# A long convolution with a feed-forward layer: filter made in the first transform's layout, kept in SBUF and interleaved with u

## The chip, the cores and the metric

The kernel runs on one core of a Trainium2 chip. The time is device microseconds from start to end of one execution; of several runs the median counts. The profile shows one execution, instruction by instruction: TensorE (PE, with its weight loads as PEld), VectorE (DVE), ScalarE (ACT), GpSimd (POOL) and SyncE (SP), which issues all DMAs here.

## The reference, cut to what matters

```python
batch, seq, d_model = (2, 12480, 128)      # filter_order 64, d_ff 2048
h_mlp = np.maximum(pos_emb @ w1, 0.0) @ w2
h_filt = h_mlp * np.exp(-0.01 * pos)[:, None]
u = x * v
L = 2 * S
Uf = np.fft.rfft(u, n=L, axis=1)
Hf = np.fft.rfft(h_filt, n=L, axis=0)
y = np.fft.irfft(Uf * Hf[None, :, :], n=L, axis=1)[:, :S, :]
x = (x * y).reshape(B * S, D)
h = x @ w_in
g = np.maximum(h, 0.0) + alpha * np.minimum(h, 0.0)
out = g @ w_out
```

There are 256 signals u (2 batches by 128 channels) and 128 filter signals h, each of 12480 samples, convolved by way of Fourier transforms. The result, gated by x, goes through a layer of 2048 hidden units.

## The kernel before

A signal is a matrix of 98 rows by 128 columns (sample = row x 128 + column). The work has four stages, one after the other, written out by hand for each engine and tied by semaphores.

**Filter.** Fourteen chunks, each of 448 positions of either half of the sequence. TensorE makes the hidden layer (`r_ps`, from `pos` and `w1d`), ScalarE the relu (`rb`), TensorE the output (`h_ps`, two products with `w2d`, channels on the partitions), VectorE multiplies by the window into `ho`, and SyncE stores it to `hT` in HBM. Two waits end the stage: TensorE waits for all windows, SyncE and ScalarE for all stores.

**First transform.** Signals go in groups of four (`G`), 64 groups of u, then 32 of h. For a u group SyncE loads x and v (`xvb`, four buffers), VectorE multiplies them (`gate_in`, into `ub`, two buffers). For an h group the signals are loaded back from `hT` into `xvb`, two groups a load. TensorE multiplies each signal by `d1` into `a_ps` (four buffers of PSUM), with the signal as the stationary matrix; an fp32 matmul shows as two instructions. ScalarE keeps 28 of the 46 pairs of frequencies in `A` (L636). VectorE copies the 18 others (L755) into `sp_sb`, which is stored to `spill` in HBM: a chunk is 12 groups, `sp_sb` has two buffers, six DMAs (pieces) store a chunk. VectorE runs through `stage` of group g and then `gate_in` of group g + 2.

**Second transform.** For each of 91 frequencies k, ScalarE and VectorE split `A` in a high and a low part (`Ah`, `Al`), TensorE multiplies by `fm` (twelve products into `x_ps`), the u part is multiplied by the filter part (`H`, `P1`, `P2`, `Y`), transformed back (`b_ps`) and stored to `bd`. Between k = 21 and k = 63 the spilled pairs are loaded back into freed rows of `A` (`reload`), and the weights of the last stage are loaded and split.

**Feed-forward.** 64 tiles of 390 columns: last transform and gate by x, hidden layer (`f_ps`), activation, output (`o_ps`).

The order of the DMAs is that in which SyncE's code stands, one queue; each issue waits in line behind the one before. Its main loop before:

```python
for gi in range(NGR):
    if gi + 4 < UGR:
        load_x(gi + 4)
...
    if gi >= ST1 and gi % 2:
        store_spilled(sp, gi // ST1 - 1, gi % ST1 // 2)
```

Memory of the stages overlaps: `sp_sb` lies where the second transform has `P1`, `P2`, `Y` and `Bs`, and the feed-forward part's weights and buffers lie in rows of `A` that are done.

Of the kernel before, what the change touches and what calls it, by code (L numbers as in the profile page):

```python
# [12 lines left out]
FO = 64  # L13
F = 2048
# [7 lines left out]
CG = 4  # L22
NCK = D // (G * CG)
CW = G * CG * 3
ST1 = CG * 3
NGR = NSIG // G
UGR = NU // G
PAIRS = (K1 + 1) // 2
# [11 lines left out]
CH = 448  # L40
NCH = SP_ // 2 // CH
# [20 lines left out]
def build(nc, dft2, posT, w1, w2, winj, wins, xv, dft1, idft2, dft3, xg, w_in, w_out, alpha, out):  # L62
    hT = nc.dram_tensor("hT", (D, SP_), F32, kind="Internal").ap()
# [4 lines left out]
    with ctx:  # L68
# [12 lines left out]

        with ExitStack() as c:
            w1d = sb(c, "w1d", [128, 128])
            w2d = sb(c, "w2d", [128, 2, D])
            winj_sb = sb(c, "winj_sb", [128, CH])
            wins_sb = sb(c, "wins_sb", [128, 2 * NCH])
            pos = sb(c, "pos", [128, 4, CH])
            rb = sb(c, "rb", [128, 2, CH])
            table_sb = sb(c, "table_sb", [128, 1])
            ho = sb(c, "ho", [128, 4, 2, CH])  # L90
            r_ps = pb(c, "r_ps", [128, 2, 512])
            h_ps = pb(c, "h_ps", [128, 2, 2, 512])

        with ExitStack() as c:

            A = sb(c, "A", [128, KEPT * NCK * 4 * CW])
            d1 = sb(c, "d1", [ROWS, NP])
            im = sb(c, "im", [128, 128])
            with ExitStack() as c1:
                xvb = sb(c1, "xvb", [ROWS, 4, G, 2, N2])  # L100
                ub = sb(c1, "ub", [ROWS, 2, G, N2])
                a_ps = pb(c1, "a_ps", [128, 4, G, 256])
                sp_sb = sb(c1, "sp_sb", [128, 2, SPILLED * 4, CW])

# [8 lines left out]
            Bs = sb(c, "Bs", [128, 2, 2, NU])  # L113
            x_ps = pb(c, "x_ps", [128, 2, 2, 512])
            b_ps = pb(c, "b_ps", [128, 2, 2, NU])

        with ExitStack() as c:


            with ExitStack() as c0:  # L120
                w1s = sb(c0, "w1s", [128, F])
                w2s = sb(c0, "w2s", [128, FC, D])
            w1l = sb(c, "w1l", [128, F], F32R)
            w2l = sb(c, "w2l", [128, FC, D], F32R)
            al = sb(c, "al", [128, FC])
            oma = sb(c, "oma", [128, FC])
            w1h = sb(c, "w1h", [128, F], F32R)
            w2h = sb(c, "w2h", [128, FC, D], F32R)
            d3 = sb(c, "d3", [K1, D3S, GN, 2, ROWS])
            xgb = sb(c, "xgb", [128, 2, T])  # L130
            pq = sb(c, "pq", [K1, RINGS, 2, 2, 2, D])
            bb = sb(c, "bb", [K1, RINGS, 2, 2, 2, D])
# [73 lines left out]
        def uses(n):  # L206

            return n + 1
# [737 lines left out]
```

## Time and profile before

| | |
|---|---|
| median of three runs | 1744.56 us (1734.68 to 1745.34) |
| the profiled execution | 1741.24 us, of it 1739.4 us from first to last instruction |
| busy of the span | PE 96%, PEld 92%, DVE 77%, ACT 68%, POOL 28% |
| mean granted TensorE clock | 0.984 of full speed |
| DMA | 180.63 MB, HBM read 121.69 MB and written 57.21 MB |

The shares are means over stages that have different limits; the page's strip of the span in 40 slices shows it: DMA is at 6 to 9 tenths in the first eleven slices, and at 1 or 2 after. PE busy time is modelled for its ends, so a full slice does not say that TensorE could do no more.

### The profile page before, as it was taken

To read this page: it belongs to the slowest core of one execution; us is meant where nothing else is said; L and a number is where in the kernel's file an instruction comes from. 1 tells how busy PE (TensorE), PEld (TensorE's weight loads), DVE (VectorE), ACT (ScalarE), POOL (GpSimd) and SP (SyncE) were. 2 spreads that over 40 slices of the span, in tenths; PEclk is the share of its full clock that TensorE was granted. 3 is DMA by queue.
4 is the path that set the end of the run, shared out by engine and by line. 5 is a ranking of instruction groups with operands and counts; after the bars stand their busy time and mean duration, and the time that the engine had idled before them with its cause. 6 is when DMAs were issued, how large, how long until landed. Compare 5 with 4: busy or idle time off the path is not lost.

```text
span 1739.4 us, 26657 instructions
## 1 busy us (share of the span) xinstructions
PE 1675.0 (96%) x9294; PEld 1597.1 (92%) x9294; DVE 1341.6 (77%) x2120; ACT 1185.2 (68%) x2263; POOL 484.5 (28%) x263
## 2 busy tenths in 40 slices
PE   7887899999969999999999999999999999999998
PEld 3677878888859999999999999999999999999998
DVE  3654289999957887888788788878878887888786
ACT  2222366777747777777777777777777777777776
POOL 0000000000003333344333334434333343443333
PEclk9989899999989999999999999999999999999999
DMA  7888667998641111111211111121111112111200
GB/s 239 275 280 262 206 188 220 304 296 260 181 143 40 46 43 52 52 43 43 67 43 43 51 53 43 43 64 47 43 48 56 43 43 61 50 43 43 61 19 15
DMA packets 162624, 180.63 MB, mean 104 GB/s; under 512 B 10658, under 2 KB 134492, under 8 KB 162492
## 3 DMA queue, kind: packets, MB, share of 16 engines
q1 hardware_dynamic: 162492, 178.94, 34.3%
q8 instruction: 74, 1.21, 0.3%
q14 instruction: 58, 0.48, 0.1%
HBM read 121.69 MB, written 57.21 MB: 103 GB/s over the span
## 4 chain that ended last, share of the span: by engine, by line
PE 90%; DMA 4%; DVE 2%; issue 1%; ACT 1%; SPq 1%; POOL 0%; POOLq 0%; DVEq 0%; ACTq 0%
PE o_ps L596 11%; PE f_ps L584 11%; PE f_ps L586 11%; PE f_ps L585 10%; PE o_ps L598 10%; PE o_ps L597 10%; PE a_ps L522 5%; PE b_ps L554 4%; PE x_ps L529 4%; PE x_ps L530 4%; PE x_ps L531 3%; PE y_ps L575 3%; PE y_ps L574 3%; DMA spill<-sp_sb 2%; DVE ub L745 1%
## 5 line engine op out<-in xcount | busy, mean ns | idle before, releaser
L841 DVE SCALAR_TENSOR_TENSOR gf<-ng,oma,f_ps 128x390 f32<-128x390 f32 x1024 | 617.5, 619 | 188.4 <-ACT ng L696 166.2
L474 POOL TENSOR_TENSOR gl<-gf,gh 128x780 fp32r<-128x780 f32 x256 | 483.6, 1889 | 885.7 <-ACT gh L700 885.7
L696 ACT ACTIVATE ng<-f_ps 128x390 f32<-128x390 f32 x1024 | 502.0, 490 | 255.4 <-PE f_ps L586 248.0
L700 ACT ACTIVATE gh<-gf 128x780 fp32r<-128x780 f32 x512 | 438.6, 857 | 39.7 <-DVE gf L841 39.6
L596 PE MATMUL o_ps<-gh,w2h 128*128 128x390 f32 x1024 | 358.9, 350 | 1.9 <-POOL gl L474 1.9
L584 PE MATMUL f_ps<-zh,w1h 128*128 128x390 f32 x1024 | 356.1, 348 | 1.9 <-DVE zl L831 1.9
L586 PE MATMUL f_ps<-zh,w1l 128*128 128x390 f32 x1024 | 350.8, 343 | 0.0
L598 PE MATMUL o_ps<-gh,w2l 128*128 128x390 f32 x1024 | 349.2, 341 | 0.0
L585 PE MATMUL f_ps<-zl,w1h 128*128 128x390 f32 x1024 | 348.7, 341 | 0.0
L597 PE MATMUL o_ps<-gl,w2h 128*128 128x390 f32 x1024 | 345.8, 338 | 0.0
L846 DVE TENSOR_TENSOR gl<-gf,gh 128x780 fp32r<-128x780 f32 x256 | 248.9, 972 | 46.4 <-ACT gh L700 38.6
L597 PEld LDWEIGHTS o_ps<-gl,w2h 128*128 128x128 f32 x1024 | 196.2, 192 | 0.0
L584 PEld LDWEIGHTS f_ps<-zh,w1h 128*128 128x128 f32 x1024 | 193.1, 189 | 2.1 <-issue 2.1
L596 PEld LDWEIGHTS o_ps<-gh,w2h 128*128 128x128 f32 x1024 | 192.2, 188 | 2.7 <-POOL gl L474 2.5
L585 PEld LDWEIGHTS f_ps<-zl,w1h 128*128 128x128 f32 x1024 | 192.6, 188 | 0.0
L586 PEld LDWEIGHTS f_ps<-zh,w1l 128*128 128x128 f32 x1024 | 192.1, 188 | 0.0
L598 PEld LDWEIGHTS o_ps<-gh,w2l 128*128 128x128 f32 x1024 | 192.1, 188 | 0.0
L636 ACT ACTIVATE A<-a_ps 128x448 f32<-128x448 f32 x96 | 52.1, 543 | 126.5 <-PE a_ps L522 119.7
L781 DVE TENSOR_TENSOR P<-x_ps,H 128x512 f32<-128x512 f32 x182 | 116.9, 683 | 19.0 <-ACT H L665 18.8
L529 PE MATMUL x_ps<-Ah,fm 128*128 128x384 f32 x273 | 123.0, 451 | 4.4 <-DVE Al L763 4.4
L522 PE MATMUL a_ps<-d,ub 98*128 98x184 f32 x512 | 96.9, 344 | 25.4 <-DVE ub L745 25.2
L522 PEld LDWEIGHTS a_ps<-d,ub 98*128 98x128 f32 x512 | 85.6, 202 | 37.0 <-DVE ub L745 33.8
(57 smaller groups left out, 1852.0 us busy)
## 6 DMA issues: line engine op xcount, KB each, us to landing
xvb<-in_xv SPq DMA_DIRECT2D x64, 392.0 KB
fm<-dft SPq DMA_DIRECT2D x91, 256.0 KB, 3.2
bd<-Bs SPq DMA_DIRECT2D x91, 256.0 KB, 3.6
pq<-bd SPq DMA_DIRECT2D x124, 182.0 KB
spill<-sp_sb SPq DMA_DIRECT2D x48, 288.0 KB, 5.6
A<-spill SPq DMA_DIRECT2D x36, 384.0 KB, 5.3
xgb<-in_xg SPq DMA_DIRECT2D x64, 195.0 KB, 2.9
out<-ob SPq DMA_DIRECT2D x64, 195.0 KB, 2.1
```

The source lines that it names most:

```text
L474: pool.tensor_tensor(gl[:, p % GP, :, 0:W], gf[:, p % FP, :, 0:W], gh[:, p % GP, :, 0:W].bitcast(F32), ALU.subtract).then_inc(gl_pool, 1)
L522: mm = pe.matmul(a_ps[:, p, j, 0:NP], signals_in[:, j, :], d1[:, :], start=True, stop=True)
L584: pe.matmul(ps, w1h[:, w], high, start=True, stop=False)
L585: pe.matmul(ps, w1h[:, w], low, start=False, stop=False)
L586: pe.matmul(ps, w1l[:, w], high, start=False, stop=True).then_inc(f_ready, 1)
L596: pe.matmul(ps, w2h[:, j, :], high, start=(j == 0), stop=False)
L597: pe.matmul(ps, w2h[:, j, :], low, start=False, stop=False)
L598: mm = pe.matmul(ps, w2l[:, j, :], high, start=False, stop=(j == FC - 1))
L696: act.activation(ng[:, q % NR, 0:W], f_ps[:, q % FR, 0:W], ACT.Relu, scale=-1.0).then_inc(ng_ready, 1)
L700: act.activation(gh[:, p % GP, :, 0:W], gf[:, p % FP, :, 0:W], ACT.Copy).then_inc(gh_ready, 1)
L841: dve.scalar_tensor_tensor(gf[:, p % FP, q % 2, 0:W], ng[:, q % NR, 0:W], oma[:, j:j + 1], f_ps[:, q % FR, 0:W], ALU.mult, ALU.add).then_i ...
L846: dve.tensor_tensor(gl[:, p % GP, :, 0:W], gf[:, p % FP, :, 0:W], gh[:, p % GP, :, 0:W].bitcast(F32), ALU.subtract).then_inc(gl_dve, 1)
```

## The change

The filter's positions are put in another order: a tile has 8 columns of the signal matrix by all 98 rows, 16 tiles. Now `rb` is the stationary matrix and `w2d` the moving one, so the output comes with the 98 rows on the partitions, two columns by 128 channels in a product of 256 columns. VectorE multiplies by the window and writes to `h_sb` (98 partitions, channel, column), from which TensorE's first transform reads an h group without a load. `hT`, its stores, its loads and the waits for them are gone. `filter_window` works on PSUM tiles `h_ps` and, for the second half of a tile, the third buffer of `a_ps`.

The order of the groups is the list `SEQ`: 20 groups of u, then h and u in turn (32 of each), then 12 of u. The first 16 groups of u each follow a filter tile. Signals are in 12 chunks of 32 (8 groups; before 8 chunks of 48), each of u or of h alone, and `sp_sb` has three buffers. The pieces of a chunk are issued four to nine groups after its last group. `a_ps` has three buffers (two in the first 20 groups), `xvb` five. `A` is laid out by chunk first, then by pair, and the buffers of the feed-forward part are placed anew in it; what that part computes, and in which order, is as before.

```diff
-CG = 4
-NCK = D // (G * CG)
-CW = G * CG * 3
-ST1 = CG * 3
+NCK = 12
+CW = NSIG // NCK
+ST1 = CW // G
 NGR = NSIG // G
 UGR = NU // G
+HGR = NH // G
+XB = 5
+ALONE = 20
+SEQ = [("u", n) for n in range(ALONE)]
+SEQ += [(kind, n + (ALONE if kind == "u" else 0)) for n in range(HGR) for kind in ("h", "u")]
+SEQ += [("u", n) for n in range(ALONE + HGR, UGR)]
...
-CH = 448
-NCH = SP_ // 2 // CH
+TOK = 8
+TILES = N2 // TOK
+PW = TOK // 2 * ROWS
...
-    hT = nc.dram_tensor("hT", (D, SP_), F32, kind="Internal").ap()
...
-        SP_STORED = NCK // 2 * PIECES * 16
+        NA = 2 * ALONE + 0
+        SP_STORED = NCK // 3 * PIECES * 16
+        U_AT = [i for i in range(NGR) if SEQ[i][0] == "u"]
+        H_AT = [i for i in range(NGR) if SEQ[i][0] == "h"]
...
+        CHUNKS_BEGUN = sorted(range(NCK), key=lambda c: [chunk_of(i) for i in range(NGR)].index(c))
+        LAST_OF = {c: max(i for i in range(NGR) if chunk_of(i) == c) for c in range(NCK)}
...
+        def psum_of(i):
+
+            return i % 2 if i < ALONE else (i - ALONE) % 3
+
+        def psum_before(i):
+
+            return max((k for k in range(i) if psum_of(k) == psum_of(i)), default=None)
...
-            n = SPILLED // PIECES
-            eng.wait_ge(s_evac, (c + 1) * ST1)
-            eng.dma_start(spill[c, :, piece * n:(piece + 1) * n, :],
-                          sp_sb[:, c % 2, piece * n * 4:(piece + 1) * n * 4, :]
-                          .rearrange("q (s k) j -> q s (k j)", s=n)).then_inc(sp_stored[c % 2], 16)
+            n, e = SPILLED // PIECES, staged(c) % 3
+            eng.wait_ge(s_evac, LAST_OF[c] + 1)
+            eng.dma_start(spill[place(c), :, piece * n:(piece + 1) * n, :],
+                          sp_sb[:, e, piece * n * 4:(piece + 1) * n * 4, :]
...
+            rows = slice(2 * (k % 2), 2 * (k % 2) + 2)
+            return A[:, :, slot_of(k), rows, :].rearrange("q c k j -> q k c j")
...
             return x[:, k % 2, :, :].rearrange("q r (c j) -> q r c j", c=NCK)
+
+        def signals(x):
...
             def load_x(u):
-                if u >= 4:
-                    sp.wait_ge(u_ready, u - 3)
-                sp.dma_start(xvb[:, u % 4, :, :, :], xv[u]).then_inc(xv_loaded[u % 4], 16)
+                if u >= XB:
+                    sp.wait_ge(u_ready, u - XB + 1)
+                e = (u + 1) % XB
...
-                store_h(c, c % 4, c // 4)
...
-            def load_h(m):
-
-                if m < 4:
-                    sp.wait_ge(u_ready, UGR - 3 + m)
-                else:
-                    sp.wait_ge(a_ready, UGR + 2 * (m - 3))
-                sp.dma_start(xvb[:, m % 4, :, :, :].rearrange("a g t b -> a (g t) b"),
-                             hT[2 * G * m:2 * G * (m + 1), :].rearrange("j (a b) -> a j b", a=ROWS))\
-                  .then_inc(h_loaded[m % 4], 16)
...
+
+            for i in range(NGR):
+                kind, n = SEQ[i]
+                if kind == "u" and n + XB < UGR:
+                    load_x(n + XB)
+                if i + 4 < TILES:
+                    load_pos(i + 4)
+                if i == NGR - 3:
+                    sp.wait_ge(u_ready, UGR - 3)
                     for k in range(TABLES):
                         load_mats(k)
-
+                for c in range(NCK):
+                    if LAST_OF[c] + 4 <= i < LAST_OF[c] + 4 + PIECES:
+                        store_spilled(sp, c, i - LAST_OF[c] - 4)
+            for c in range(NCK):
+                for piece in range(PIECES):
...
+
+            def filter_back(m, part):
+
+                ps = h_ps[0:ROWS, :] if part == 0 else a_ps[0:ROWS, 2, 0:2, :].rearrange("a g n -> a (g n)")
+                pe.wait_ge(relu_done, m + 1)
+                if m:
+                    pe.wait_ge(hwin_done, 2 * m - 1 + part)
+                for i in range(2):
+                    at = (2 * part + i) * ROWS
+                    mm = pe.matmul(ps[:, i * 256:(i + 1) * 256], rb[:, m % 2, at:at + ROWS],
+                                   w2d[:, :, :].rearrange("o f d -> o (f d)"), start=True, stop=True)
+                mm.then_inc(h_ready, 1)
+
+            def first_transform(i):
+
+                kind, n = SEQ[i]
+                if kind == "u":
+                    pe.wait_ge(u_ready, n + 1)
+                    signals_in = ub[:, n % 2, :, :]
+                else:
+                    pe.wait_ge(hwin_done, 2 * TILES)
+                    signals_in = h_sb[:, n * G:(n + 1) * G, :]
+                if psum_before(i) is not None:
+                    pe.wait_ge(s_evac, psum_before(i) + 1)
+                for j in range(G):
+                    mm = pe.matmul(a_ps[:, psum_of(i), j, 0:NP], signals_in[:, j, :], d1[:, :], start=True, stop=True)
+                mm.then_inc(a_ready, 1)
...
+                filter_back(m, 0)
+                if m + 1 < TILES:
+                    filter_hidden(m + 1)
+                filter_back(m, 1)
+                first_transform(m)
+            for i in range(TILES, NGR):
+                first_transform(i)
...
+            def keep(i):
+                g = SEQ[i][1] % ST1
+                act.wait_ge(a_ready, i + 1)
+                act.activation(A[:, place(chunk_of(i)), :, :, g * G:(g + 1) * G].rearrange("q s k j -> q (s k) j"),
+                               a_ps[:, psum_of(i), :, 0:KEPT * 4].rearrange("q j k -> q k j"),
                                ACT.Copy).then_inc(a_evac, 1)
...
+            def filter_window(m, part):
+                ps = h_ps[0:ROWS, :] if part == 0 else a_ps[0:ROWS, 2, 0:2, :].rearrange("a g n -> a (g n)")
+                dve.wait_ge(h_ready, 2 * m + part + 1)
+                n = TOK // 2
+                spot = slice((2 * m + part) * n, (2 * m + part + 1) * n)
+                dve.scalar_tensor_tensor(
+                    h_sb[:, :, spot], ps.rearrange("a (n d) -> a d n", n=n), wina[:, 0:1],
+                    winb[:, spot].unsqueeze(1).broadcast_to([ROWS, D, n]), ALU.mult, ALU.mult).then_inc(hwin_done, 1)
+
...
+                e = (u + 1) % XB
+                dve.wait_ge(xv_loaded[e], 16 * ((u + 1) // XB + (1 if e else 0)))
                 if u >= 2:
-                    dve.wait_ge(a_ready, u - 1)
-                dve.tensor_tensor(ub[:, u % 2, :, :], xvb[:, u % 4, :, 0, :], xvb[:, u % 4, :, 1, :],
+                    dve.wait_ge(a_ready, U_AT[u - 2] + 1)
+                dve.tensor_tensor(ub[:, u % 2, :, :], xvb[:, e, :, 0, :], xvb[:, e, :, 1, :],
                                   ALU.mult).then_inc(u_ready, 1)
 
...
+            def stage_spilled(i):
+                c, g = chunk_of(i), SEQ[i][1] % ST1
+                n = staged(c)
+                dve.wait_ge(a_evac, i + 1)
+                if n >= 3 and g == 0:
+                    dve.wait_ge(sp_stored[n % 3], n // 3 * PIECES * 16)
+                dve.tensor_copy(sp_sb[:, n % 3, :, g * G:(g + 1) * G],
+                                a_ps[:, psum_of(i), :, KEPT * 4:NP].rearrange("q j k -> q k j")).then_inc(s_evac, 1)
+
+            gate_in(0)
+            for m in range(TILES):
+                filter_window(m, 0)
+                gate_in(m + 1)
+                filter_window(m, 1)
+                stage_spilled(m)
+            for i in range(TILES, NGR):
+                kind, n = SEQ[i]
+                if kind == "u" and n + 1 < UGR:
+                    gate_in(n + 1)
+                stage_spilled(i)
```

VectorE, from the end of the filter stage before: four windows, then copy and gate in turn (`ho` window, `ub` gate, `sp_sb` spill copy).

```order
L735 SCALAR_TENSOR_TENSOR ho<-h_ps,wins_sb,winj_sb 128x448 x4
L745 TENSOR_TENSOR ub<-xvb 98x512 x2
L755 COPY sp_sb<-a_ps 128x72x4
L745 TENSOR_TENSOR ub<-xvb 98x512
L755 COPY sp_sb<-a_ps 128x72x4
```

VectorE now, at the end of the tile passes and the start of the groups in turn (L726 is the window, L735 the gate, L744 the spill copy).

```order
L726 SCALAR_TENSOR_TENSOR h_sb<-h_ps,wina,winb 98x128x4
L735 TENSOR_TENSOR ub<-xvb 98x512
L726 SCALAR_TENSOR_TENSOR h_sb<-a_ps,wina,winb 98x128x4
L744 COPY sp_sb<-a_ps 128x72x4
L735 TENSOR_TENSOR ub<-xvb 98x512
L744 COPY sp_sb<-a_ps 128x72x4
L735 TENSOR_TENSOR ub<-xvb 98x512
L744 COPY sp_sb<-a_ps 128x72x4
L735 TENSOR_TENSOR ub<-xvb 98x512
L744 COPY sp_sb<-a_ps 128x72x4
L735 TENSOR_TENSOR ub<-xvb 98x512
L744 COPY sp_sb<-a_ps 128x72x4 x2
```

A pass has two windows, a gate and a copy; where h and u alternate, there is one gate to two copies.

TensorE now, in the passes: the two halves of a tile, the next tile's hidden layer between them, then a transform group of u.

```order
L484 MATMUL h_ps<-w2d,rb 98x256 x2
L474 MATMUL r_ps<-pos,w1d 128x392
L484 MATMUL a_ps<-w2d,rb 98x256 x2
L500 MATMUL a_ps<-d,ub 128x184 x4
L484 MATMUL h_ps<-w2d,rb 98x256 x2
L474 MATMUL r_ps<-pos,w1d 128x392
```

Before, TensorE ran all filter products and then all transform groups:

```order
L493 MATMUL h_ps<-rb,w2d 128x448 x4
L522 MATMUL a_ps<-d,ub 128x184 x256
L522 MATMUL a_ps<-d,xvb 128x184 x128
```

SyncE now, in the groups h and u in turn: spill pieces of 192 KB, two to a load for six groups, then fewer. Before it issued one piece of 288 KB after every two loads, all through the stage.

```order
L318 DMA xvb<-in_xv 98x1024
L267 DMA spill<-sp_sb 128x384 x2
L318 DMA xvb<-in_xv 98x1024
L267 DMA spill<-sp_sb 128x384
L318 DMA xvb<-in_xv 98x1024
L267 DMA spill<-sp_sb 128x384 x2
L318 DMA xvb<-in_xv 98x1024
```

The pieces now come in bursts, each with its chunk.

## Rows read from the trace of the kernel before

**Rows 1.** Busy time by stretch: us, busy (x instructions) per engine, clock, DMA share, GB/s

```profile
46.00:177.00 131.00, 107.06 (x574) 96.25 (x575) 70.44 (x135) 38.54 (x71) 0.00 (x0) 0.93 0.86 272
177.00:221.00 44.00, 36.76 (x196) 35.97 (x194) 11.07 (x26) 13.88 (x26) 0.00 (x0) 0.84 0.68 209
290.00:420.00 130.00, 129.11 (x612) 106.69 (x611) 119.71 (x184) 93.05 (x229) 0.20 (x1) 1.00 0.99 301
520.00:1739.00 1219.00, 1214.60 (x7128) 1213.70 (x7127) 980.06 (x1524) 922.40 (x1655) 483.17 (x256) 1.00 0.16 46
```

**Rows 2.** The chain of waits: start us, us, what

```profile
21.20 1.50 PE h_ps L493 x4
22.70 0.75 PE r_ps L485 x2
...
50.50 1.53 PE a_ps L522 x8
...
52.05 0.55 ACT A L636
...
53.00 0.69 DVE ub L745
...
53.73 1.53 PE a_ps L522 x8
...
84.79 5.98 DMA spill<-sp_sb
...
153.57 6.77 DMA spill<-sp_sb
```

**Rows 3.** Timeline: start, us, engine, line, what, idle before

```profile
10.58 0.20 ACT L621 ACTIVATE table_sb<-winj_sb 128x1 f32<-128x1 f32 x1 [8.42 <-DMA wins_sb<-in_wins]
11.50 3.30 PE L493 MATMUL h_ps<-rb,w2d 128*128 128x448 f32 x4 [4.09 <-ACT rb L627]
...
175.82 6.71 PE L522 MATMUL a_ps<-d,xvb 98*128 98x184 f32 x42
...
188.45 0.54 ACT L636 ACTIVATE A<-a_ps 128x448 f32<-128x448 f32 x1 [5.34 <-PE a_ps L522]
...
220.12 0.54 ACT L636 ACTIVATE A<-a_ps 128x448 f32<-128x448 f32 x1 [0.70 <-PE a_ps L522]
222.68 0.51 PE L529 MATMUL x_ps<-Ah,fm 128*128 128x384 f32 x1 [2.59 <-DVE Al L763]
```

**Rows 4.** Waits, 76 to 350 us: total us, times, longest

```profile
DVE sp_sb L755 <- DMA spill<-sp_sb: 25.6, 6, 6.5
```

**Rows 5.** Durations ns min/median/max by line; last, the page's group of L841

```profile
L755 DVE COPY sp_sb<-a_ps x96: 446/457/459, 49.4 to 220.7; 128x288 f32<-128x288 f32 x96
L735 DVE SCALAR_TENSOR_TENSOR ho<-h_ps,wins_sb,winj_sb x28: 673/679/685, 15.1 to 45.1; 128x448 f32<-128x448 f32 x28
L745 DVE TENSOR_TENSOR ub<-xvb x64: 679/681/693, 45.7 to 161.8; 98x512 f32<-98x512 f32 x64
L763 DVE TENSOR_TENSOR Al<-A,Ah x91: 943/947/957, 221.6 to 488.6; 128x768 fp32r<-128x768 f32 x91
...
L841 DVE SCALAR_TENSOR_TENSOR gf<-ng,oma,f_ps 128x390 f32<-128x390 f32 x1024 | 617.5, 619 | 188.4 <-ACT ng L696 166.2
```

**Rows 6.** DMA queue, 95 to 160 and 440 to 490 us: packets, MB, share

```profile
q1 hardware_dynamic: 6833, 18.52, 88.2%
...
q1 hardware_dynamic: 11260, 8.45, 61.5%
```

**Rows 7.** DMA issues of the page: times, KB, us to landing

```profile
xvb<-in_xv SPq DMA_DIRECT2D x64, 392.0 KB
spill<-sp_sb SPq DMA_DIRECT2D x48, 288.0 KB, 5.6
```

**Rows 8.** The chain of waits in the second transform

```profile
388.04 0.86 PE b_ps L554 x2
...
404.02 0.86 PE b_ps L554 x2
```

## Prediction before the run

> **What bounds the kernel now.** I first cut the span into its stages by the table of busy time per stretch [rows 1]. There is a filter stage up to 46 us, the first transform of u up to 177 us, that of the filter up to 221 us, the second transform (frequencies k) up to 498 us, and from 520 us the feed-forward part. In that last stage TensorE is busy 1214.60 of 1219 us. The change leaves its instructions, shapes and order alone, so 1219 us stay. What is to be won lies before 221 us. The second transform runs on TensorE too (129.11 of 130 us between 290 and 420 us), but there the DMA share is 0.99. So the edit has to be followed in two places: what it gives before 221 us, and what it may cost in a stretch whose queues are full.
>
> The chain of waits tells what holds the first stage [rows 2]. In the filter stage the chain is TensorE's own: two products h_ps of 448 columns in 1.50 us, one r_ps in 0.75 us, per chunk 2.25 us, fourteen chunks. In the u groups the pattern repeats every two groups: matmuls 1.53, keep A 0.55, the copy to sp_sb begun, the gate product ub 0.69, next matmuls; the starts 50.50 and 53.73 are 3.24 us apart, and so it goes on, so 1.62 us a group. TensorE alone would need less: in the filter's groups, where no gate is in the ring, 42 matmul instructions take 6.71 us [rows 3], 0.156 each, so 1.25 us for the eight of a group. On top come waits for the spill at each chunk's start, where VectorE wants a buffer of sp_sb that is still being stored: 25.6 us in six waits, the longest 6.5 [rows 4]. Between the chain's spill rows at 84.79 and 153.57 lie 36 groups, 1.91 us each, hence 0.29 x 12 = 3.5 us per chunk over 1.62. One such wait also brings TensorE down to its 1.2 GHz level: after 185.02 the next keep comes 5.34 us later [rows 3], and the stretch 177 to 221 us has a granted clock of 0.84.
>
> **The change part by part.** I build the new stage from rows and compare its end with 220.12 us, where the last keep starts [rows 3].
>
> Start. The relu waited for winj and wins until 10.58 us [rows 3], and the first h_ps product ran at 11.50 us. Two loads are still waited for, but the wide one (224 KB) is now 49 KB, and only one pos load is queued beside it; d1, tenth issue and behind one xvb load, is waited for too. I take 10 us (bounds 9 and 11.5). The first products ran at half clock (four instructions in 3.30 us against 1.50 later). One tile pass begins so: add 2. TensorE gets going in full at 12.
>
> Tile passes, 16. Each has one r_ps of 392 columns and four h products of 256 columns, each in two instructions, and one transform group. At 0.375 us per 448 columns [rows 2] that is 2 x 0.328 + 8 x 0.214 + 1.25 = 3.62 us, 57.9 in all. Do the other engines hide? VectorE has two window products of 512 elements. No row has that shape. The window row has 679 ns for 448 elements, the gate 681 ns for 512 from SBUF [rows 5]. The same operation takes 619 ns for 390 elements, so 60 ns for 58 more, 1.03 ns each: 679 + 64 x 1.03 = 745 ns. Pass: 2 x 0.745 + 0.681 + 0.457 = 2.63, under 3.62. If that cover went, each microsecond over 3.62 would cost 16. ScalarE has 0.54 + 0.54. Loads are 401 + 201 KB, 166 GB/s against 285 measured. So 12 + 57.9 = 69.9.
>
> Four more u groups with two PSUM buffers: the ring of gate and keep as before, 4 x 1.62 = 6.5, to 76.4.
>
> 64 groups in turn filter, u. A filter group needs no gate, so the gate ring spans four groups instead of two, 5.0 us of TensorE against 3.24 of ring: TensorE is the later one, at 1.25 us, 79.7 in all. Three PSUM buffers: from the end of a group to its buffer free is keep 0.55, perhaps a gate 0.68, copy 0.46 us, 1.7 together, while TensorE needs 2.5 for the next two. Demand on DMA: 32 xvb loads of 401 KB and 46 spill pieces of 197 KB, 21.9 MB in 80 us, 274 GB/s. Between 95 and 160 us 18.52 MB moved in 65 us at a share of 88.2% [rows 6], 323 GB/s if full. It fits, at 85%. What is late next is the spill buffer. By the order of issues, a chunk's sixth piece goes out nine groups after its last group. For three chunks (groups 36, 52, 68) that is where the next user of the buffer begins. SyncE runs some three groups ahead, so the store has 4 us, and landing took 5.6 us [rows 7]; of 1.6 us late, PSUM covers most. For the other six chunks two or more groups are between. I charge 4 us in all: 160.1.
>
> Twelve u groups alone, 12 x 1.62 = 19.4. Here 6.2 MB (seven xvb, twelve pieces, four fm) meet 19.4 us, 320 GB/s, the full rate: plus 1. The stage ends at 180.5, 39.6 us earlier.
>
> Gone are the 14 stores to hT, the 16 loads from it and the wait between. They cost nothing of their own beyond the stage that I have built anew: that lies within the 39.6.
>
> Second transform. ScalarE and VectorE read A in 12 runs per row. The subtraction took 943 to 957 ns over all k, for KEPT rows in one run and for reloaded ones in eight [rows 5]: nothing. The reload keeps its bytes, but its runs fall from 768 to 512 bytes: 36 loads of 128 x 4 runs, 18,432 packets, become 27,648. Two stretches give a price: 6833 packets with 18.52 MB took 917 us of the 16 engines together, 11260 with 8.45 MB took 492 [rows 6]. Solved, a packet costs 9 ns and a KB 46 ns. 9216 more packets: 83 us over 16 engines, 5.2 us of a stretch that is full. Bounds: 0, if slack between the stores takes it (the chain shows little of them now); 5.2 if all lands on the path. Today the chain shows one such stall, 388.04 to 404.02 for five k of 2.94, 1.3 us too long [rows 8]. I take 3. The spill's own runs fall from 2304 to 1536 bytes, 3072 packets more, 1.7 us of DMA time inside the 85%.
>
> The Trainium skill, "DMA: Bandwidth & Descriptors" (Specifications), gives 512 B as the smallest transfer at line rate. By it the new reload is just not penalised, and this term would be 0 and the time 3 us less. The solved rows show a price per packet at every size, so I keep 3.
>
> Sum: 1741.24 (the profiled run, span 1739.4 and 1.8 around it) - 39.6 + 3 = 1704.6. The median of the runs shown, 1744.56, lies 3.3 higher; that moves the forecast to **1708 us**.
>
> **The rivals.** (a) The three near chunk starts stall in full: 3 x 3.5 in place of 4, and after each stall a group or two at half clock, 1.25 us each. That is 10.3 us more, time 1718. For it: pieces issue in bursts of six along with the loads, at 317 GB/s while they last. Against: three buffers for two. (b) The interleaved groups don't reach 1.25: the ring of 1.62 persists because the gate stands behind the copy on VectorE, or the DMA mean is 285 and not 323 with bunching. 64 x 0.37 = 24 us, so 1732. Against it stand the filter's groups today. This is the case in which the change does not do what it says. (c) The reload's packets each cost what they do now, 9 + 0.75 x 46 = 44 ns: 9216 x 44 / 16 = 25 us on the full stretch, 1730. The near-linear price speaks against. (d) Window products slow for their layout, reading PSUM at a stride of 128 elements and writing runs of four. If doubled to 1.49 us a pass takes 4.1 on VectorE, 0.5 x 16 = 8, hence 1716. Against it: the copy to sp_sb also reads across and writes runs of four, 457 ns for 288 elements, 160 over 1.03 each, where the gate has 154 [rows 5]. [...] (e) The time does not move: all nine later chunk starts cost the 3.5 us of now: 31.5 in place of 4, gain 9, 1735. (f) Slower: the same place, a higher price. A chunk is now 8 groups and not 12, so there are nine starts that can wait for a spill buffer where six waited. The change loses once a start costs (36.6 + 4) / 9 = 4.5 us. At the longest wait seen, 6.5, it is 58.5, in place of 4: 1762. Against it, the store now has nine groups of time at least.
>
> **How the numbers follow.** Forecast (1700 to 1714) 0.50; better than that, to 1694, where stalls and reload cost nothing and the start is at 9 us, 0.12; (a) 0.14; (b) 0.08; (c) 0.04; (d) 0.05; (e) 0.04; (f) 0.03. The range 1694 to 1728 takes in the first two, (a), (d) and the milder half of (b) and (c). This kernel's runs tell 1% (17 us) from no change. Faster by more than that: all but (e), (f) and half of (b) and (c), 0.87; same 0.10; slower 0.03, which is (f).
>
> **What would show it.** The first x_ps matmul starts near 183 us instead of 222.68 [rows 3]; passes are 3.6 us apart; the interleaved groups 1.25 us; window products near 745 ns; VectorE's waits for the spill under 10 us; the second transform 3 us longer than now, with stalls only between k = 21 and 63; the rest 1219 us. I am wrong if the interleaved groups stand at 1.6 or more, if the clock falls below 0.9 before the second transform, or if the window takes over 1.2 us.

## The result and the profile after

The changed kernel takes 1693.4 us (median of four runs, 1689.11 to 1698.54), the one before 1740.7 us (median of four). The ratio is 0.9731, 95% interval 0.9684 to 0.9778: 47 us less. The forecast was 1708, range 1694 to 1728. The sign and most of the size came as said, but the time lies 0.6 us under the range. The profiled execution took 1695.27 us (span 1693.5); the rest of this section compares its span with that of before, 45.9 us longer.

The table of busy time by stretch, of the changed kernel, answers to [rows 1]. Its stretches are those of the new timeline: tile passes, groups in turn, last groups of u, two parts of the second transform, feed-forward.

```profile
0.00:70.00 70.00, 61.56 (x286) 49.05 (x287) 39.05 (x64) 17.48 (x33) 0.66 (x6) 1.00 0.65 185
77.00:160.00 83.00, 78.67 (x478) 77.49 (x477) 43.73 (x88) 32.55 (x60) 0.00 (x0) 0.96 0.81 246
160.00:180.00 20.00, 17.62 (x106) 16.15 (x105) 13.28 (x26) 7.10 (x14) 0.00 (x0) 1.00 0.93 297
180.00:250.00 70.00, 66.01 (x325) 56.05 (x324) 61.31 (x91) 46.83 (x111) 0.00 (x0) 1.00 0.66 196
250.00:380.00 130.00, 127.27 (x601) 104.56 (x600) 117.36 (x179) 90.72 (x224) 0.61 (x1) 1.00 0.99 293
480.00:1693.00 1213.00, 1207.82 (x7149) 1206.32 (x7148) 979.20 (x1532) 932.79 (x1663) 482.53 (x256) 1.00 0.16 47
```

In the first stage the granted clock is now 0.96 to 1.00, where before had 0.84 and 0.93. Where each stage ends has to be read elsewhere, from the rows of single lines, with the first and the last start of their instructions (durations min/median/max before them). Here the keep into A, the inverse product b_ps and the last transform y_ps, of the changed kernel:

```profile
L622 ACT ACTIVATE A<-a_ps x96: 543/543/546, 16.8 to 185.2; 128x448 f32<-128x448 f32 x96
L546 PE MATMUL b_ps<-Y,im x182: 592/592/697, 195.2 to 461.5; 128*128 128x512 f32 x182
L566 PE MATMUL y_ps<-d,bb x504: 248/275/504, 473.0 to 1656.1; 91*128 91x98 f32 x84, 91*128 91x97 f32 x84
```

and the same lines of the kernel before, of which only the first stage's end stood in [rows 3]:

```profile
L554 PE MATMUL b_ps<-Y,im x182: 592/592/697, 231.8 to 495.6; 128*128 128x512 f32 x182
L574 PE MATMUL y_ps<-d,bb x504: 247/275/502, 506.8 to 1702.9; 91*128 91x98 f32 x84, 91*128 91x97 f32 x84
```

So the last keep starts 34.9 us earlier (220.1 to 185.2). From there to the first y_ps it is 287.8 us where it was 286.7: 1.1 back. From the first y_ps to the end it is 1220.5 us where it was 1232.6: 12.1 us less, in a part whose instructions and order did not change. With 34.9 gained, 1.1 lost and 12.1 gained, the three add up to 45.9.

The chain of waits shows the tile passes, one after the other at 3.63 us, TensorE's own:

```profile
10.11 2.00 PE h_ps L484 x4
12.11 1.31 PE r_ps L474 x2
13.42 1.71 PE a_ps L484 x4
15.12 1.64 PE a_ps L500 x8
16.76 0.86 PE h_ps L484 x4
17.62 0.66 PE r_ps L474 x2
18.28 0.86 PE a_ps L484 x4
19.14 1.25 PE a_ps L500 x8
20.39 0.86 PE h_ps L484 x4
```

and, later in the stage, what stands between long stretches of matmuls:

```profile
75.59 19.19 PE a_ps L500 x120
94.81 0.55 ACT A L622
95.38 0.47 DVE sp_sb L744
95.85 0.18 SPq L267
96.07 4.80 DMA spill<-sp_sb
101.03 0.32 issue
101.34 0.69 DVE ub L735
102.08 20.32 PE a_ps L500 x128
...
166.17 1.53 PE a_ps L500 x8
167.72 0.55 ACT A L622
168.33 0.34 issue
168.67 0.69 DVE ub L735
169.41 1.53 PE a_ps L500 x8
```

In the groups in turn a chunk's last piece lands at 100.9, the copy that waited for it runs, and only behind it on VectorE the gate product that TensorE wants. In the last groups the old ring is back, 3.24 us for two groups, as in [rows 2]. The durations of the window answer to [rows 5], the waits of the stage (0 to 180 us) to [rows 4]:

```profile
L726 DVE SCALAR_TENSOR_TENSOR h_sb<-h_ps,wina,winb x16: 741/742/751, 12.1 to 68.6; 98x512 f32<-98x512 f32 x16
L726 DVE SCALAR_TENSOR_TENSOR h_sb<-a_ps,wina,winb x16: 745/751/752, 15.2 to 69.9; 98x512 f32<-98x512 f32 x16
```

```profile
PE a_ps L500 <- DVE ub L735: 7.7, 10, 1.7
DVE sp_sb L744 <- DMA spill<-sp_sb: 7.0, 3, 3.1
```

The second row counts one wait too few. These are the first copies into a buffer of `sp_sb` for the groups numbered 36, 52 and 68 (from 0), where the prediction had a chunk's buffer come free late:

```profile
100.97 0.46 DVE L744 COPY sp_sb<-a_ps 128x288 f32<-128x288 f32 x1 [2.64 <-DMA spill<-sp_sb]
123.02 0.46 DVE L744 COPY sp_sb<-a_ps 128x288 f32<-128x288 f32 x1 [3.29 <-ACT A L622]
146.43 0.46 DVE L744 COPY sp_sb<-a_ps 128x288 f32<-128x288 f32 x1 [3.08 <-DMA spill<-sp_sb]
```

The profile puts the middle one down to a keep, but the keep of its own group had ended at 120.5, and the only other thing that this copy waits for is the store of its buffer. So this was a wait for the store too. Counted from the end of their own keeps, the three copies came 1.9, 2.5 and 2.3 us late. TensorE, at the second of them:

```profile
120.98 1.41 PE L500 MATMUL a_ps<-d,h_sb 98*128 98x184 f32 x8
124.12 2.00 PE L500 MATMUL a_ps<-d,ub 98*128 98x184 f32 x8 [1.73 <-DVE ub L735]
125.91 2.65 PE L500 MATMUL a_ps<-d,h_sb 98*128 98x184 f32 x8
128.37 1.44 PE L500 MATMUL a_ps<-d,ub 98*128 98x184 f32 x8
```

Group starts are 1.25 us apart where nothing waits. Here one group comes 1.9 us late, and the one behind it takes 2.46 us: TensorE is at the lower of its two clock levels (granted 0.83 between 119 and 129 us).

### The profile page after: what moved, and what is told of

Read it like the earlier page. It is cut to its first block, busy times and chain, and to the rows that moved or that the text cites. A ratio compares the mean times of both kernels' runs of the same rounds, so it can differ in the third digit from the quotient of the medians.

```text
span 1693.5 us, 26688 instructions
## 1 busy us (share of the span) xinstructions
PE 1651.2 (98%) x9370; PEld 1586.5 (94%) x9370; DVE 1340.7 (79%) x2124; ACT 1191.4 (70%) x2265; POOL 483.8 (29%) x263
## 4 chain that ended last, share of the span: by engine, by line
PE 93%; DMA 2%; DVE 2%; issue 1%; ACT 1%; SPq 0%; POOL 0%; POOLq 0%; ACTq 0%; DVEq 0%
PE f_ps L576 11%; PE f_ps L578 11%; PE o_ps L588 11%; PE o_ps L590 11%; PE f_ps L577 10%; PE o_ps L589 10%; PE a_ps L500 6%; PE b_ps L546 4%; PE x_ps L521 3%; PE y_ps L567 3%; PE y_ps L566 3%; PE x_ps L522 3%; PE x_ps L523 3%; DMA bd<-Bs 1%; PE h_ps L484 1%
## 5 line engine op out<-in xcount | busy, mean ns | idle before, releaser
L576 PE MATMUL f_ps<-zh,wa 128*128 128x390 f32 x1024 | 355.0, 347 | 1.9 <-DVE zl L829 1.9
L588 PE MATMUL o_ps<-gh,wa 128*128 128x390 f32 x1024 | 349.2, 341 | 2.1 <-POOL gl L464 2.1
L578 PE MATMUL f_ps<-zh,wa 128*128 128x390 f32 x1024 | 348.5, 340 | 0.0
L590 PE MATMUL o_ps<-gh,wa 128*128 128x390 f32 x1024 | 348.1, 340 | 0.0
L577 PE MATMUL f_ps<-zl,wa 128*128 128x390 f32 x1024 | 347.1, 339 | 0.0
L589 PE MATMUL o_ps<-gl,wa 128*128 128x390 f32 x1024 | 346.8, 339 | 0.0
L577 PEld LDWEIGHTS f_ps<-zl,wa 128*128 128x128 f32 x1024 | 194.8, 190 | 0.0
L576 PEld LDWEIGHTS f_ps<-zh,wa 128*128 128x128 f32 x1024 | 192.8, 188 | 2.1 <-issue 2.1
L588 PEld LDWEIGHTS o_ps<-gh,wa 128*128 128x128 f32 x1024 | 192.1, 188 | 2.8 <-POOL gl L464 2.8
L589 PEld LDWEIGHTS o_ps<-gl,wa 128*128 128x128 f32 x1024 | 194.2, 190 | 0.0
L578 PEld LDWEIGHTS f_ps<-zh,wa 128*128 128x128 f32 x1024 | 194.1, 190 | 0.0
L590 PEld LDWEIGHTS o_ps<-gh,wa 128*128 128x128 f32 x1024 | 193.9, 189 | 0.0
L566 PE MATMUL y_ps<-d,bb 91*128 91x98 f32 x504 | 96.9, 274 | 11.5 <-issue 10.9
```

What stands on the lines that cost most here:

```text
L576: pe.matmul(ps, weight(W1H, j), high, start=True, stop=False)
L577: pe.matmul(ps, weight(W1H, j), low, start=False, stop=False)
L578: pe.matmul(ps, weight(W1L, j), high, start=False, stop=True).then_inc(f_ready, 1)
L588: pe.matmul(ps, weight(W2H, j), high, start=(j == 0), stop=False)
L589: pe.matmul(ps, weight(W2H, j), low, start=False, stop=False)
L590: mm = pe.matmul(ps, weight(W2L, j), high, start=False, stop=(j == FC - 1))
```

## Experiments: why the feed-forward part got shorter

Only the places of its tiles in SBUF changed there. All kernels of this section move tiles and nothing else. The measure is the stretch from the first to the last y_ps start, 63 tiles of 16 hidden chunks with six matmuls each: 1196.1 us before, 1183.1 in the changed kernel, 13 us apart. It is steady: over all runs of one layout it repeats within 0.3 us. The expectations speak of the period of a chunk; 1.080 us answers to 1196 and 1.067 to 1183. Most of the difference sits in one product of the six, the one of gh with the high output weights. Here are its row before, in the changed kernel, and in the changed kernel with the old places, which comes below:

```profile
L596 PE MATMUL o_ps<-gh,w2h 128*128 128x390 f32 x1024 | 358.9, 350 | 1.9 <-POOL gl L474 1.9
L588 PE MATMUL o_ps<-gh,wa 128*128 128x390 f32 x1024 | 349.2, 341 | 2.1 <-POOL gl L464 2.1
L593 PE MATMUL o_ps<-gh,wa 128*128 128x390 f32 x1024 | 359.2, 351 | 2.0 <-POOL gl L469 1.9
```

**Padding behind d3 in the kernel before.**

```diff
             d3 = sb(c, "d3", [K1, D3S, GN, 2, ROWS])
+            sb(c, "pad", [128, 16])
```

> The kernel before, with 64 bytes of padding after d3, so that xgb, pq, bb, zf, zh, zl, ng, gf, gh, gl and ob of the feed-forward part start at a multiple of 128 bytes; before, they started 64 bytes past one. Nothing else changes. Feed-forward period per hidden chunk (six matmuls): 1.080 us in before, 1.067 in after. Theory A (TensorE's moving operands zh, zl, gh, gl cost time when they start 64 bytes off a multiple of 128): period 1.067, 12 to 14 us faster. Theory B (it is where the weights lie, w1h, w1l, w2h, w2l): period 1.080, same time. Theory C (not the layout, but how the part is entered or what runs beside it): 1.080, same time.

Measured: 1728.99 us, ratio 0.9950 (0.9929 to 0.9971), stretch 1186.0 us (510.6 to 1696.6). Ten of the thirteen us come with 64 bytes of padding. That shows that the layout does it, against theory C, and fitted theory A best.

**All tiles of the part moved by 384 bytes**, in the kernel before (`sb(c, "pad", [128, 96])` ahead of w1s).

> The kernel before, with 384 bytes of padding ahead of all feed-forward tiles: every one moves by 384 bytes (a multiple of 128, not of 512), weights included. Theory A: the moving operands are still 64 bytes off a multiple of 128, so the period stays 1.080 us. Theory B: the weights move from 0 and 128 to 384 and 0 bytes past a multiple of 512, as they lie at 384 in after, so the period changes, to 1.067 if that is the cause. Theory C: 1.080.

Measured: stretch 1196.2 us (502.3 to 1698.5), time 1736.75 in one run. Moving everything together changes nothing, as A had it; B, in its form of absolute places, fell.

**The changed kernel, gh and gl 64 bytes on** (`sb(c, "pad", [128, 16])` ahead of gh).

> The changed kernel, with 64 bytes of padding ahead of gh and gl alone, so that these two moving operands of the output products start 64 bytes off a multiple of 128; zh, zl and the weights stay. Theory A: the output half of the period gets slower by 10 ns per chunk, period 1.067 to about 1.077 us, 10 us slower in the feed-forward part. Theories B and C: period 1.067.

Measured: 1182.9 us (469.6 to 1652.5), no change. **And everything 64 bytes off** (lead `[128, 80]` in place of `[128, 96]`).

> The changed kernel, with the lead ahead of all tiles cut from 384 to 320 bytes: everything, weights and moving operands of all stages, starts 64 bytes off a multiple of 128. Theory A: period 1.080 us or more in the feed-forward part, 12 to 14 us slower. Theory B: the same change, if weights at an odd 64 bytes cost too. Theory C: period 1.067, same time.

Measured: 1183.0 us (474.3 to 1657.3); ratio to before 0.9730 (0.9701 to 0.9759), as the changed kernel. Theory A fell with both: 64 bytes off a multiple of 128 is no harm in itself.

**The distance from the weights**, in two kernels (`[128, 48]` ahead of gh in the changed kernel; `[128, 80]` behind d3 in the one before).

> The changed kernel with 192 bytes of padding ahead of gh and gl alone. The earlier runs speak against absolute alignment (everything 64 bytes off: period unchanged) and for the place of the moving operands relative to the weights, modulo 512 bytes: 192 in before (period 1.080 us), 256 with 64 bytes of padding (1.069), 0 in after (1.067), 64 for gh and gl alone (1.067). Theory D (relative place 192 costs in the product concerned): the output half gets 10 ns longer, period 1.077 to 1.080. Theory E (something else that the padding in before moved, such as oma against ng): period stays 1.067.

> The kernel before with 320 bytes of padding after d3, so that the moving operands lie at 0 bytes modulo 512 from w1h and w2h as in after (and 128 from w1l and w2l). Theory D: period 1.067 to 1.070 us, 11 to 13 us off the feed-forward part. Theory E: no forecast for this place; 1.080 would speak for it.

Measured: 1183.4 us (465.8 to 1649.2), so theory D fell, and 1186.0 us (503.9 to 1689.9), the same as with 64 bytes. The second is inside what D gave, but the first is not.

**Which tiles.** The padding of 64 bytes now ahead of gh, and ahead of ng:

> The kernel before with the 64 bytes of padding ahead of gh, gl and ob alone; xgb to gf stay where they were. Padding ahead of all of them had taken the period from 1.080 to 1.069 us, all of it in the output products. Theory F (it is where gh and gl, the moving operands of those products, lie): 1.069. Theory G (it is where tiles of the other engines lie, ng and gf): 1.080.

> The same padding ahead of ng, so that ng, gf, gh, gl and ob move by 64 bytes and zf, zh, zl do not. Theories F and G: 1.069. If zh and zl matter (theory H): 1.080.

Measured: 1189.0 us (503.9 to 1692.9) and 1189.1 us (504.9 to 1694.0). Seven of the ten us come with gh and gl, TensorE's moving operands; ng and gf, which other engines alone read and write, add nothing (G fell, and H, which gave no gain at all for the padding ahead of ng). The other three need zh and zl, TensorE's as well, or a tile ahead of them.

**The weights.** In the kernel before, al and oma (128 bytes) lay between w1l, w2l and w1h, w2h. Now they lie behind:

```diff
-            al = sb(c, "al", [128, FC])
-            oma = sb(c, "oma", [128, FC])
             w1h = sb(c, "w1h", [128, F], F32R)
             w2h = sb(c, "w2h", [128, FC, D], F32R)
+            al = sb(c, "al", [128, FC])
+            oma = sb(c, "oma", [128, FC])
```

> The kernel before with al and oma (128 bytes) moved from ahead of w1h to behind w2h; w1h and w2h lie 128 bytes lower, d3 and all that follows stay. Theory F in the form that the place of gh, gl relative to w2h counts (192 bytes modulo 512 before, 320 now, 192 from w2l in neither): the period changes. Theory I (what counts is gh and gl at an odd multiple of 64 while the weights are at an even one, whatever the distance): 1.080.

Measured: 1180.1 us (508.2 to 1688.3), 16 us less, shorter than in the changed kernel, with gh and gl where they were (I fell). It was run again in several executions:

> The kernel before with al and oma moved behind w2h (128 bytes), timed. The single look showed the span of the 64 tiles 16 us shorter. Theory K: 13 to 17 us faster than before, ratio 0.990 to 0.993, with no other change to the kernel. If the rest of the execution takes it back: ratio 0.997 to 1.000.

Measured: 1723.04 us against 1740.13, ratio 0.9911 (0.9879 to 0.9944). So the whole execution is 17 us shorter, not only the stretch.

**The changed kernel with all but the weights 64 bytes on** (padding in each chunk behind the weights; ob in another chunk for room).

> The changed kernel with every feed-forward tile but the weights moved by 64 bytes: weights at an even multiple of 64, all others at an odd one, as in before (ob moved to another chunk for room). Theory I, if it needs zh and zl odd too: period 1.080 and the feed-forward part 12 us longer. Theory J (the layout of the change is safe because the weights lie 14 KB apart by eights, not end to end): 1.067.

Measured: 1180.0 us (475.4 to 1655.4). J (1183) was nearer than I (1196), and missed by 3 us: this is the shortest layout, equal to that with al behind.

**The deciding one: the old places in the new kernel.** Weights w1h, w2h 128 bytes on from w1l, w2l, all else 320 on, modulo 512; chunks, distances in KB and everything else as in the change, but for ob, which moved to another chunk for room.

```diff
+                high = p in (0, 1, 4, 5)
+                if high:
+                    sb(c, f"high{p}", [128, 32])
                 wa.append(sb(c, f"wa{p}", [128, 8, 128], F32R if p < 8 else F32))
-                gap = AE - 8 * 128
+                gap = AE - 8 * 128 - 80
+                sb(c, f"pad{p}", [128, 48 if high else 80])
...
+            sb(c, "pad", [128, 80])
             gh = sb(c, "gh", [128, GP, 2, T], F32R)
```

> The changed kernel, with the feed-forward tiles at the places modulo 512 bytes that they had in before, relative to each other: w1h and w2h 128 bytes on from w1l and w2l, all others 320 on. (Chunks, order, everything else as in the change.) Theory K (the period is set by these places modulo 512, weights and moving operands together): 1.080 us, 12 to 13 us more in the feed-forward part than the changed kernel. Theory L (it is something else of the layout, such as weights end to end or the distances in KB): 1.065 to 1.069.

Measured:

```profile
L571 PE MATMUL y_ps<-d,bb x504: 248/275/502, 466.8 to 1662.8; 91*128 91x98 f32 x84, 91*128 91x97 f32 x84
```

1196.0 us: the length of before, to 0.1 us. So the other differences between the two kernels have no part in the 13 us. The time was 1701.05 us in one run.

**Is it the weights alone?** w1h and w2h moved by 128 bytes in the changed kernel, the others left.

> The changed kernel with w1h and w2h alone moved by 128 bytes; w1l, w2l and all other tiles stay at the same place modulo 512. Theory M (the two weights of a product must lie at the same place modulo 512, their difference alone costs): 1.080 us per chunk, 13 us more. Theory N (it takes this difference and the moving operands at 320 bytes together, as in before; the runs with padding ahead of the moving operands gave 1.071 to 1.074 with the weights still 128 apart): 1.067 to 1.075 us, 0 to 6 us more.

Measured: 1183.2 us (474.6 to 1657.8). M fell, N held at its lower end: it takes both, weights apart and moving operands at the wrong distance.

In one table, places modulo 512 relative to w1l and w2l:

| w1h, w2h | zh, zl | gh, gl | stretch, us | kernels |
|---|---|---|---|---|
| 128 | 320 | 320 | 1196.0 to 1196.2 | before, all moved by 384, old places in the new kernel |
| 128 | 320 | 384 | 1189.0, 1189.1 | padding ahead of gh or ng |
| 128 | 384 or 128 | as zh | 1186.0 | padding behind d3 |
| 128 | 0 | 0 | 1183.2 | high weights moved, changed kernel |
| 0 | 0 | 0, 64 or 192 | 1182.9 to 1183.4 | changed kernel and three of its kin |
| 0 | 64 or 320 | as zh | 1180.0, 1180.1 | all but weights 64 on; al behind |

Shown is that these places set the length, and that each layout repeats. Why they do is not shown; the table is no rule for distances that it does not have.

## Experiments: the first stage

**No alternation.** 32 groups of u, the 32 of the filter, 32 of u.

```diff
-SEQ += [(kind, n + (ALONE if kind == "u" else 0)) for n in range(HGR) for kind in ("h", "u")]
-SEQ += [("u", n) for n in range(ALONE + HGR, UGR)]
+SEQ += [("u", n) for n in range(ALONE, 32)]
+SEQ += [("h", n) for n in range(HGR)]
+SEQ += [("u", n) for n in range(32, UGR)]
```

> The changed kernel with the order of the groups changed alone: 32 groups of u, then the 32 of the filter, then 32 of u, no alternation. Filter output still in SBUF, tiles still interleaved with the first 16. Theory P (what alternation gives is freedom from the ring of gate and keep, 1.62 us a group against 1.25): 32 groups more at 1.62, so the stage is 12 us longer, less 4 to 9 us of spill waits that vanish or plus 3 us of DMA shortage in the u groups; last keep near 188 to 198 us. Rival Q (the gain comes from hT and the tiles, alternation gives nothing): last keep at 183 to 187 us.

**Filter tiles ahead**, in all engines' loops; TensorE's part:

```diff
                 filter_back(m, 1)
-                first_transform(m)
-            for i in range(TILES, NGR):
+            for i in range(NGR):
```

> The changed kernel with the 16 filter tiles ahead of all transform groups, not interleaved with the first 16 of u. Output in SBUF, alternation and buffers as in the change. Theory P: the tiles take 16 x 2.37 = 38 us, and the 16 groups of u now run in the ring at 1.62 in place of 1.25 us: 6 us longer; with loads held back during the tiles, up to 6 us more of waiting for xvb; last keep near 190 to 197 us. Rival Q (interleaving tiles gives nothing): 185 us.

Last keeps of the two:

```profile
L623 ACT ACTIVATE A<-a_ps x96: 543/543/546, 17.3 to 188.8; 128x448 f32<-128x448 f32 x96
```

```profile
L621 ACT ACTIVATE A<-a_ps x96: 544/544/547, 52.8 to 190.1; 128x448 f32<-128x448 f32 x96
```

These two numbers need the spread beside them. Seven kernels have the code of the changed one up to this point: it (185.2 us), and six of the layout kernels (181.1, 184.8, 180.0, 180.9, 188.1 and 184.4 us). The mean of their last keeps is 183.5. In all seven the copies at groups 36, 52 and 68 came late, by 1.6 to 2.8 us each. The granted clock between 77 and 165 us parts them: the three kernels at 1.00 ended at 180.0 to 181.1 us, the four at 0.94 to 0.98 at 184.4 to 188.1 us. Two of them have nearly the same late copies (6.1 and 6.2 us together) and end 3.9 us apart, at clocks of 0.96 and 1.00. The two orders end 5 and 7 us after the mean, at the low end of what theory P gave. The kernel with blocks had a clock of 1.00 in that stretch, and ended 8 us after the three that had it too. With one execution each, P is supported, and Q not excluded.

Neither piece is the main part. Each of the two kernels, which leaves out one piece, keeps 30 us or more of the 35. That the rest comes from what both share (no store and load back of h, no wait between the stages, a third staging buffer) is likely, but these were not taken apart.

**The ring.** Three buffers ub, and gate_in two groups ahead.

```diff
-                if u >= 2:
-                    dve.wait_ge(a_ready, U_AT[u - 2] + 1)
+                if u >= 3:
+                    dve.wait_ge(a_ready, U_AT[u - 3] + 1)
...
-                if kind == "u" and n + 1 < UGR:
-                    gate_in(n + 1)
+                if kind == "u" and n + 2 < UGR:
+                    gate_in(n + 2)
```

> The changed kernel with three buffers ub and the gate product made two groups ahead. Theory P (u groups that follow each other are held by the ring of keep, copy and gate at 1.62 us, because ub has two buffers): the 16 such groups go to 1.25 to 1.35 us, and a gate no longer stands late behind a copy that waits for the spill buffer: last keep 6 to 10 us earlier, 171 to 179 us against 180 to 185. Rival R (DMA is what holds the last twelve groups, 6.2 MB in 19 us): 0 to 3 us.

The keep's row and two stretches of the table:

```profile
L622 ACT ACTIVATE A<-a_ps x96: 543/543/545, 17.0 to 172.7; 128x448 f32<-128x448 f32 x96
```

```profile
76.00:166.00 90.00, 90.00 (x578) 89.70 (x576) 56.35 (x112) 39.12 (x72) 0.00 (x0) 1.00 0.89 280
```

172.7 us, 11 under the mean and 7 under the earliest of the seven. TensorE is busy in all of 90 us, at full clock, and P held. But the third buffer did more than P said. P let the copies wait and took the gate product out from behind them; here no copy waits for the spill buffer at all. SyncE issues a load, and the pieces behind it, once a gate product has freed an `xvb` buffer, so with the gates made two groups ahead the stores are issued earlier too: the last piece that group 36 waits for goes out 5 us before that group's keep, where it was 2.5 us. This run does not tell how much each of the two gives. What is next is DMA: near the end of the stage the chain has an xvb load of 7.15 us, from 163.22.

**Pieces two by two**, on top of it (`if i == LAST_OF[c] + 4 + piece // 2`).

> As the kernel with three ub, and the six spill pieces of a chunk issued two by two, so that the last goes out three groups earlier. Theory S (the waits for the spill buffer at three or four chunk starts, 7 us in the changed kernel, come from pieces issued late): they fall under 2 us, 1 to 4 us more. Rival T (the DMA engines are the limit, or the bursts delay the loads): no gain, waits for xvb appear.

Measured: last keep 173.0 us, 1682.34 us in one run, beside 1683.56. No gain in the stage, as T said: the waits for the spill buffer had already gone with the third ub, and VectorE waits for loads (16.2 us, of them 10.5 for the first). So S could not be tested here.

**Both, and the shortest layout.**

> The kernel with three ub and paired pieces, and all feed-forward tiles but the weights moved by 64 bytes (the place that gave the shortest period, 1.065 us). Theories P, S and K: 8 to 14 us from the first stage and 3 us from the period, 1678 to 1685 us median against 1693 of the changed kernel. If R and T hold: 1687 to 1692 us.

Measured, four runs: 1680.66 us (1678.77 to 1683.17), ratio to before 0.9671 (0.9636 to 0.9705), where the changed kernel has 0.9731. Last keep 173.1, stretch of the 63 tiles 1180.1 us (461.5 to 1641.6). The changed kernel was not run beside it, but its fastest run (1689.11) is above the slowest here. The medians are 12.7 us apart, of which by the two stretches some 10 come from the ring and 3 from the layout.

## Why the prediction was wrong

**The step that failed** is in its first part: the change leaves the instructions, shapes and order of the feed-forward part alone, "so 1219 us stay". They did not: 12.1 us went there. The diff moved every tile of that part, and I had not costed the moves. The old places modulo 512 bytes put into the new kernel bring 13 us back, and moving 128 bytes in the old kernel saves 16. Without this gain the measured time would have been near 1706 (an estimate, 1693.4 + 12.1), inside the range, and the new kernel with the old places took 1701.05 us in its one run.

The whole miss is 14.6 us, 1708 against 1693.4. From profiled run to profiled run the sum gave 1704.6, and 1695.27 was measured: 12.1 us less in the feed-forward part, 1.9 less in the second transform, 4.7 more in the first stage. The other 5.2 us come from the step to the median. I had added 3.3 us for it; with a fourth run the median before was 1740.7, so nothing was to be added, and the profiled run after lies 1.9 over its own median.

Point by point, in the order of the sum:

- Start: h_ps at 10.11 us, forecast 10. The half clock at the start cost 3.0 us (the first pass takes 6.65 us to the next one's 3.63) in place of 2.
- Passes: 3.63 us, forecast 3.62. Window products 742 and 751 ns, forecast 745: the rival of slow strided reads and runs of four (d) is out. The Trainium skill, "SBUF — State Buffer" (Door 1: The DMA port swizzle, its note on cachelines), gives full bandwidth from two hits on a line of 16 bytes. The runs of four fp32 elements that this product writes are within that, and the trace agrees.
- Groups in turn: they start at 76.8, forecast 76.4, and end at 166.2, so they took 89.4 us in place of 83.7. Between stalls the starts are 1.25 us apart, as said (though 42 instructions in 6.71 us are 0.160 each and not 0.156). **The mis-sized term** is what the late copies cost: 4 us forecast, some 8.4 measured. I had a store 1.6 us late, and the three were 1.9 to 2.5 us late; but I let PSUM's slack absorb most of it. The wait went another way: behind the waiting copy stands the gate product, and it has only some 0.6 us of slack, so TensorE stood 1.2, 1.9 and 1.7 us, together 4.8. After the second and third stall it ran some groups at half clock, which cost 3.6 us more; that I had only in rival (a). The last 1.2 us lie at the two ends of the stretch.
- Last twelve groups: 19.0 us, forecast 20.4. The DMA shortage that I had added only appeared once the ring was gone.
- Stage end: 185.2 us in this execution, forecast 180.5. Three of the seven kernels with this code end at 180.0 to 181.1: those in which the clock did not fall. That the sum hits these is in part luck, as the last twelve groups make up for what the start and the stalls took more.
- Second transform: b_ps from first to last took 263.8 us before and takes 266.3 now, where I had forecast 3 more for the reload's smaller packets. This pair is too little to go by. Over the eight kernels with before's code it is 263.8 to 265.0 us, mean 264.4, and over the twelve of the change 263.9 to 267.3, mean 265.4: 1.0 us more. The Trainium skill, "DMA: Bandwidth & Descriptors" (Specifications), has 512 bytes as the smallest transfer at line rate, so by it nothing would be lost; 1.0 us lies between that and my 3, with ranges that overlap, and decides nothing.
- Rivals: (a) was half of what happened, through the gate product and the clock; (b), (c), (e) and (f) did not come.
- Range: its lower end, 1694, does not follow from what it is said to stand for. With stalls and reload at nothing and the start at 9 us, the sum gives 1700.

## What to carry to other kernels

A change that moves tiles is a change of every stage that reads them. Where TensorE runs without gaps, compare the length of the same loop before and after, and try a pad of 64 or 128 bytes before explaining a per cent by something deeper. When a buffer wait is costed, look first at what is queued behind the waiting instruction on its engine, and only then at the buffer's own slack, and add the groups that TensorE may run at half clock behind the stall. And in a ring of several engines ask which buffer count closes it: one more ub was worth 10 us, and earlier stores on top of it nothing.

## What the runs showed of the hardware

The same 63 tiles of the feed-forward part, with all engines' orders unchanged, take 1180 to 1196 us by the places of weights and moving operands modulo 512 bytes, 1.4% apart. Absolute place did not matter: all tiles moved by 384 bytes in one kernel and by 64 in the other gave the old length to 0.1 us. Relative places did, and in no order that I had expected: most of my theories of single places fell on it.

After stalls of 1.9 and 1.7 us TensorE ran the second group behind the stall in 2.46 and 2.42 us in place of 1.25; after one of 1.2 us it did not. Seven kernels with the same first stage ended it at 180.0 to 181.1 us where the granted clock stayed at 1.00, and at 184.4 to 188.1 us where it fell.
